# POOL subtracts in pieces of 256 columns, and the first layer's down products are dealt out between the gate set and the value set

**Trace summary.** How to read it: one execution, slowest core, us unless ns; L and a number is a source line. 1 busy time by engine, 2 the same in 40 slices (tenths; PEclk the granted TensorE clock), 3 DMA queues, 4 the chain that set the end, 5 groups by cost and what they waited for, 6 DMA issues and landing times.

```text
span 967.4 us, 15201 instructions
## 1 busy us (share of the span) xinstructions
PE 934.2 (97%) x5512; PEld 887.1 (92%) x5512; DVE 716.8 (74%) x1281; ACT 486.6 (50%) x940; POOL 577.6 (60%) x482
## 2 busy tenths in 40 slices
PE   7989999998988999989999999999999999999998
PEld 5878888887777999989999999999999999999998
DVE  6898666868878888886888987766677665656555
ACT  4766344343424444334444346665767566665642
POOL 2443232243368877876777866676676866666651
PEclk9999999999999899999999999999999999999999
DMA  7632121211112222221222212122223222242211
GB/s 218 202 106 93 64 75 61 91 55 44 66 66 65 67 66 66 67 66 48 68 66 69 69 55 66 61 70 66 66 67 131 76 56 77 66 142 66 67 44 65
DMA packets 39497, 74.89 MB, mean 77 GB/s; under 512 B 4480, under 2 KB 6400, under 8 KB 39424
## 3 DMA queue, kind: packets, MB, share of 16 engines
q1 hardware_dynamic: 38992, 73.51, 24.3%
q10 hardware_dynamic: 432, 0.43, 0.2%
HBM read 69.20 MB, written 4.72 MB: 76 GB/s over the span
## 4 chain that ended last, share of the span: by engine, by line
PE 80%; DVE 12%; issue 3%; ACT 2%; DMA 1%; POOL 1%; SPq 1%; DVEq 0%; ACTq 0%; POOLq 0%
PE bank L659 71%; PE bank L574 3%; PE bank L598 3%; DVE w_lo L1239 2%; DVE acc L1234 1%; PE bank L586 1%; DVE hid L1259 1%; DVE hid L1224 1%; DVE x_lo L1166 1%; DVE acc L1176 1%; PE bank L571 1%; PE bank L609 1%; DMA k_sb<-kT 1%; DVE acc L1085 1%; DVE acc L1161 1%
## 5 line engine op out<-in xcount | busy, mean ns | idle before, releaser
L659 PE MATMUL bank<-x_hi,w_hi 128*128 128x384 f32 (+2 forms) x864 | 295.7, 342 | 6.6 <-DVE u_sb L1224 3.5
L659 PE MATMUL bank<-x_lo,w_hi 128*128 128x384 f32 (+2 forms) x864 | 291.5, 337 | 0.0
L659 PE MATMUL bank<-x_hi,w_lo 128*128 128x384 f32 (+2 forms) x864 | 291.0, 337 | 0.0
L659 PE MATMUL bank<-w_hi,w2o_hi 128*128 128x384 f32 x576 | 194.5, 338 | 4.7 <-DVE acc L1234 4.2
L659 PE MATMUL bank<-w_hi,w2o_lo 128*128 128x384 f32 x576 | 193.0, 335 | 0.0
L659 PE MATMUL bank<-w_lo,w2o_hi 128*128 128x384 f32 x576 | 192.9, 335 | 0.0
L452 POOL TENSOR_TENSOR w2o_lo<-raw_w,w2o_hi 128x512 fp32r<-128x512 f32 x72 | 101.8, 1436 | 143.9 <-ACT w2o_hi L883 143.9
L659 PEld LDWEIGHTS bank<-x_hi,w_hi 128*128 128x128 f32 x864 | 164.2, 190 | 17.8 <-issue 4.6
L659 PEld LDWEIGHTS bank<-x_hi,w_lo 128*128 128x128 f32 x864 | 164.0, 190 | 4.1
L659 PEld LDWEIGHTS bank<-x_lo,w_hi 128*128 128x128 f32 x864 | 164.2, 190 | 3.6
L1234 DVE TENSOR_TENSOR acc<-bank,acc 128x384 f32<-128x384 f32 x248 | 135.5, 553 | 41.7 <-PE bank L659 40.5
(11 more groups left out here) (86 smaller groups left out, 1503.1 us busy)
## 6 DMA issues: line engine op xcount, KB each, us to landing
raw_w<-weights SPq DMA_DIRECT2D x204, 256.0 KB, 2.7
q_sb<-qT SPq DMA_DIRECT2D x15, 288.0 KB, 3.3
k_sb<-kT SPq DMA_DIRECT2D x30, 144.0 KB, 3.5
v_sb<-v_local SPq DMA_DIRECT2D x8, 390.0 KB, 4.8
out<-acc SPq DMA_DIRECT2D x2, 1536.0 KB, 6.5
v_sb<-v_strided SPq DMA_DIRECT2D x8, 325.0 KB, 4.0
out<-acc SPq DMA_DIRECT2D x4, 384.0 KB, 2.4
mask_sb<-consts_bf ACTq DMA_DIRECT2D x1, 224.0 KB, 2.9
```

What stands on the lines that cost most here:

```text
L659: mm = nc.tensor.matmul(ps[:, 0:width], w[:, col:col + P], x, start=(first and p == 0), stop=(last and p == 2), skip_group_check=True)
```

**Starting point.**

| | before |
|---|---|
| time, median of 3 runs | 967.52 us (965.91 to 968.81) |
| the profiled execution's own time | 969.18 us, span 967.4 us |
| granted TensorE clock, mean | 0.989 |
| busy PE, DVE, ACT, POOL | 934.2, 716.8, 486.6, 577.6 us |
| prologue of the attention; chunks; layer 1's rounds; layer 2's rounds | to about 130; to about 290; to about 590; to 967 us |

**Task.**

```python
# attention: batch 4, 8 heads, 576 tokens, head width 64; half of the heads see a
# local window of 32, the others the tokens of their own residue modulo 32
attn = softmax(where(mask, q @ k.T / sqrt(64), -1e9))
x = (attn @ v), heads side by side                  # 2304 x 512
# layer 1: 512 -> 1536 -> 512
xn = x / sqrt(mean(x * x) + 1e-6) * rms_g
g = xn @ w_gate
x = (g * sigmoid(g) * (xn @ w_val)) @ w_out
# layer 2: 512 -> 2048 -> 512
out = square(max(x @ w_in, 0)) @ w_out2             # 2304 x 512
```

**Change tried.** POOL's subtractions of two-dimensional tiles run in pieces of at most 256 columns, one instruction each, and the semaphore is raised by the last; its squares run in halves. A step of layer 1's rounds goes, on TensorE, gate set, first half of the down products of the step before, value set, second half; before it was gate set, value set, both halves. VectorE's adds of the down banks move accordingly, POOL takes the next gate set's weights ahead of the step's down weights, and ACT makes the high parts of the down weights later in the step. VectorE's low parts and sums of the next round's operands run as two halves of 128x384. In the chunks the first round's operands are prepared at chunks 12 to 22 in another spacing, and the second weight set at chunk 21 instead of 22.

```diff
-SET_CHUNK = {20: 0, 22: 1}
-OPERAND_CHUNK = 12
+SET_CHUNK = {20: 0, 21: 1}
+OPERAND_CHUNK = {12: (B11,), 14: (B21, B22), 16: (T1,), 18: (T3,), 20: (T2,), 22: (T4,)}
+TOKEN_CHUNK = {14: T1, 16: T3, 18: T2, 20: T4}
+NARROW = 256
...
             load_set(0)
+            load_set(1)
             load_out(0)
-            load_set(1)
...
# POOL
+            def low_parts(lo, raw, hi):
+                for first in range(0, lo.shape[1], NARROW):
+                    cols = slice(first, min(first + NARROW, lo.shape[1]))
+                    op = nc.gpsimd.tensor_tensor(lo[:, cols], raw[:, cols], hi[:, cols].bitcast(F32), ALU.subtract)
+                return op
...
-                nc.gpsimd.tensor_tensor(lo, raw_w[:, i, :], hi.bitcast(F32), ALU.subtract).then_inc(w_split[i], 1)
+                low_parts(lo, raw_w[:, i, :], hi).then_inc(w_split[i], 1)
...
-                    nc.gpsimd.tensor_tensor(lo, raw, hi.bitcast(F32), ALU.subtract).then_inc(w_split[i], 1)
+                    if len(raw.shape) == 3:
+                        op = nc.gpsimd.tensor_tensor(lo, raw, hi.bitcast(F32), ALU.subtract)
+                    else:
+                        op = low_parts(lo, raw, hi)
+                    op.then_inc(w_split[i], 1)
...
-                nc.gpsimd.tensor_tensor(w2_lo[:, m % 2, 6 * P:], s_raw[:, :, :].rearrange("p s f -> p (s f)"),
-                                        w2_hi[:, m % 2, 6 * P:].bitcast(F32), ALU.subtract).then_inc(s_split, 1)
+                low_parts(w2_lo[:, m % 2, 6 * P:], s_raw[:, :, :].rearrange("p s f -> p (s f)"),
+                          w2_hi[:, m % 2, 6 * P:]).then_inc(s_split, 1)
...
             for n in range(STEPS1):
+                low_in(2 * n + 2)
                 low_out(n)
-                low_in(2 * n + 2)
...
# TensorE, a step of layer 1's rounds
                 for j in range(2):
                     begin_set(2 * n + j, r)
                     end_set(2 * n + j, r)
-                for j in range(2):
                     down2(n - 1, j)
...
# ACT, gated_step
                 copy_first(m)
-                high_out(n)
...
                 copy_first(m + 1)
                 next_operands(n, False)
-                if n:
-                    act.wait_ge(out_done, TILES1 + TILES2 * (n - 1))
+                high_out(n)
...
# VectorE
-            def low_operand(r, e):
+            def low_operand(r, e, k):
                 dve.wait_ge(op_hi_done, OPERANDS * r + e + 1)
                 slot = SLOT[r][e]
-                nc.vector.tensor_tensor(slots_lo[:, slot, :, :], operand(r, e), slots_hi[:, slot, :, :].bitcast(F32),
+                nc.vector.tensor_tensor(slots_lo[:, slot, k, :], operand(r, e)[:, k, :], slots_hi[:, slot, k, :].bitcast(F32),
                                         ALU.subtract).then_inc(op_ready, 1)
...
# VectorE, gated_step, gate half
-                double_silu2(n, 2)
-                double_silu2(n, 3)
+                last = begun_operands(n)[2]
+                for i in range(4):
+                    if n:
+                        add_bank(n - 1, 0, i)
+                    if i < 2:
+                        double_silu2(n, 2 + i)
+                    elif not last:
+                        next_operand(n, True, i - 2)
...
# VectorE, gated_step, value half
-                times_value(n, 2)
-                times_value(n, 3)
-                for i in range(4):
-                    if n:
-                        add_bank(n - 1, 0, i)
-                    low_hidden(n, i)
-                    if i == 1 and begun_operands(n)[2]:
-                        next_operand(n, False)
                 for i in range(4):
                     if n:
                         add_bank(n - 1, 1, i)
-                    if i == 1 and not begun_operands(n)[2]:
-                        next_operand(n, False)
+                    if i < 2:
+                        times_value(n, 2 + i)
+                    else:
+                        low_hidden(n, i - 2)
+                both_halves(n, False)
+                for i in range(2, 4):
+                    low_hidden(n, i)
```

More of the change, by code:

```diff
@@ L491, in squares_of @@
                     pool.wait_ge(squares, done - 1)
-                x = acc[:, u, bass.ds(b * S, S)]
-                nc.gpsimd.tensor_tensor(sq[:, min(u, 1), :], x, x, ALU.mult).then_inc(squares, 1)
+                halves = (slice(0, S // 2), slice(S // 2, S))
+                for half in halves:
+                    x = acc[:, u, b * S + half.start:b * S + half.stop]
+                    op = nc.gpsimd.tensor_tensor(sq[:, min(u, 1), half], x, x, ALU.mult)
+                op.then_inc(squares, 1)
                 if u:
                     pool.wait_ge(squares, done)
-                    nc.gpsimd.tensor_tensor(sq[:, 0, :], sq[:, 0, :], sq[:, 1, :], ALU.add).then_inc(squares, 1)
+                    for half in halves:
+                        op = nc.gpsimd.tensor_tensor(sq[:, 0, half], sq[:, 0, half], sq[:, 1, half], ALU.add)
+                    op.then_inc(squares, 1)
             def low_of_batch(b):
@@ L749, in begin_set @@
                 if begins:
-                    pe.wait_ge(op_ready, OPERANDS * r + OPERANDS - 2)
+                    pe.wait_ge(op_ready, 2 * (OPERANDS * r + OPERANDS - 2))
                 if m > SETS1:
@@ L756, in begin_set @@
                 if begins:
-                    pe.wait_ge(op_ready, OPERANDS * r + OPERANDS - 1)
+                    pe.wait_ge(op_ready, 2 * (OPERANDS * r + OPERANDS - 1))
                 if m:
@@ L772, in end_set @@
                 if m == FIRST_SET[r]:
-                    pe.wait_ge(op_ready, OPERANDS * (r + 1))
+                    pe.wait_ge(op_ready, 2 * OPERANDS * (r + 1))
                 multiply(b, m, A22, r, T4, True, True)
@@ L925, in high_operand @@
                 if e in T_OPS:
-                    act.wait_ge(t_done, 4 * r + T_OPS[e])
+                    act.wait_ge(t_done, 2 * (4 * r + T_OPS[e]))
                 nc.scalar.activation(slots_hi[:, SLOT[r][e], :, :], operand(r, e),
@@ L960, in _ @@
                 hidden_high(c, slot)
+                if c - 1 in SET_CHUNK:
+                    high_sums(SET_CHUNK[c - 1])
                 norm_step(batch - 1, s)
@@ L971, in _ @@
                     high1((part + 1) % 2, 2, part + 1)
-                if 0 <= c - OPERAND_CHUNK < OPERANDS:
-                    high_operand(0, c - OPERAND_CHUNK)
+                for e in OPERAND_CHUNK.get(c, ()):
+                    high_operand(0, e)
                 if c in SET_CHUNK:
                     high_in(SET_CHUNK[c])
-                    high_sums(SET_CHUNK[c])
             first_operands = {0: (B11,), 1: (B22,), 2: (T1,), 3: (T3,)}
@@ L1161, in add_tiles, with combine_tokens @@
                         nc.vector.tensor_tensor(a, ps, a, ALU.add).then_inc(out_added, 1)
-            def low_operand(r, e):
+            def low_operand(r, e, k):
                 dve.wait_ge(op_hi_done, OPERANDS * r + e + 1)
                 slot = SLOT[r][e]
-                nc.vector.tensor_tensor(slots_lo[:, slot, :, :], operand(r, e), slots_hi[:, slot, :, :].bitcast(F32),
+                nc.vector.tensor_tensor(slots_lo[:, slot, k, :], operand(r, e)[:, k, :], slots_hi[:, slot, k, :].bitcast(F32),
                                         ALU.subtract).then_inc(op_ready, 1)
-            def combine_tokens(r, e):
-                done = 4 * r + T_OPS[e] - 1
+            def combine_tokens(r, e, k):
+                done = 2 * (4 * r + T_OPS[e] - 1)
                 if done:
@@ L1174, in combine_tokens @@
                 left, right, kept = {T1: (T3, B11, B11), T3: (B22, T3, B22), T2: (B22, T1, B22), T4: (B21, T2, B21)}[e]
-                dve.wait_ge(op_ready, OPERANDS * r + kept + 1)
-                nc.vector.tensor_tensor(operand(r, e), operand(r, left), operand(r, right),
+                dve.wait_ge(op_ready, 2 * (OPERANDS * r + kept + 1))
+                nc.vector.tensor_tensor(operand(r, e)[:, k, :], operand(r, left)[:, k, :], operand(r, right)[:, k, :],
                                         ALU.subtract).then_inc(t_done, 1)
@@ L1212, in _ @@
                 attention_step(batch, s, 1, drain)
[L1213 to L1217, removed]
+                for e in OPERAND_CHUNK.get(c, ()):
+                    for k in range(2):
+                        low_operand(0, e, k)
+                if c in TOKEN_CHUNK:
+                    for k in range(2):
+                        combine_tokens(0, TOKEN_CHUNK[c], k)
             def combine(m, which, out, bank, other):
@@ L1264, in _, with next_operand @@
             last_ops = {0: (low_operand, B21), 1: (combine_tokens, T1), 2: (combine_tokens, T3), 3: (combine_tokens, T2)}
-            def next_operand(n, middle):
+            def next_operand(n, middle, k):
                 if ROUND_OF[n] + 1 < len(ROUNDS):
@@ L1269, in next_operand, with both_halves @@
                     if last:
-                        low_operand(r, T2 if middle else T4)
```

(20 more changed lines are left out.)

**After the run.** Run time went up by 2.2%.

| | before | after |
|---|---|---|
| time, median of 4 runs | 967.25 us (965.91 to 968.81) | 988.88 us (987.11 to 991.45) |
| ratio, 95% interval | | 1.0225 (1.0196 to 1.0254) |
| granted TensorE clock, mean | 0.989 | 0.979 |
| busy PE, DVE, ACT, POOL | 934.2, 716.8, 486.6, 577.6 us | 936.3, 699.8, 491.2, 630.3 us |

The kernel became slower by 21.6 us. ACT copies the first product of every set out of its bank (tile p_sb), so the starts of that copy cut the trace into parts. The copy of the first gate set came at 289.38 us before and at 287.99 after, the copy of layer 2's first set at 582.26 and 602.93. So layer 1's rounds took 292.9 us and now take 314.9, 22.0 more; the work ahead of them got 1.4 us shorter, and layer 2 with 385.1 and 385.2 us is the same.

A forecast was written before the change was run, and what follows sets the result against it. TensorE was taken to bound the kernel wherever it is fed. Of some 28 us lost (15.5 and 12.6), half was counted on: 967.5 - 14 = 953.5, predicted as 954 us, 8 in 10 between 942 and 968.

The forecast's parts named there:

- The bound: TensorE bounds the kernel where fed, as in layer 2; in layer 1's rounds, 330 to 545 us, it loses 15.5 us.
- VectorE held up by POOL: From 330 to 545 us VectorE is busy 186 us, partly waiting for POOL; pieces of 256 columns shorten POOL's hold.
- POOL pays perhaps 1.8 us a step, inside its 49 idle us: In layer 1's rounds POOL pays perhaps 1.8 us a step, within its 49 idle us of 215.
- The new order gives both turns time: 24 matmuls, 4.2 us, between gate set and value set give VectorE time in both turns; adds to acc spread.
- the forecast's 0.3: VectorE's halved operand work costs about 0.3 us apiece.
- The rival that was named: VectorE's work behind the value set delays the next gate set about 1 us in 12 steps: 979 us; slower 0.17.

**Why the prediction was wrong: a moved load made POOL's idle time a wait that counts.**

The forecast was 954 us, some 14 us faster, with 0.17 for slower; measured were 988.9 against 967.3 us, 1.0225 times the time.

**The main cause.** The change lets POOL make the low parts of a step's down weights after those of the next gate set, and ACT their high parts later. SyncE's queue loads the next down weights ahead of the value set, and may do so only when those low parts are done. So the value set's load started late, POOL stood 49.3 us ahead of its sums between 300 and 560 us, ACT waited for POOL, and the copy that TensorE needs for the next gate set stood behind that work in ACT's program: 29.4 us of waits in 11 steps, where it had been 0.2. With the two loads exchanged in SyncE's queue and nothing else, the changed kernel took 964.0 us instead of 988.9; with only the order of the down weights on POOL and ACT put back, 962.3.

**The bound: right.** The forecast said that TensorE is starved in layer 1's rounds and fed in layer 2's. All of the loss, 22.0 us, fell in the rounds, and layer 2's 385 us did not move.

**VectorE held up by POOL: right; that the size came near is partly luck.** The forecast counted on 14 us from shorter POOL instructions and from the new places of the down products together. With POOL's pieces alone the kernel before took 956.5 us, 11.0 less; the new places, as said below, gave nothing. In layer 1's rounds TensorE's waits for VectorE then fell from 9.4 to 2.8 us, but its waits for ACT and POOL rose by 6.7, so the path of the gain is not the plain one that was forecast, and only in part shown. The hold itself the traces show directly. The small instruction on 96x6 elements that took 1.26 us took 0.69 after. VectorE after, POOL beside it after, and POOL beside it before:

```profile
254.90 0.16 DVE L1124 TENSOR_TENSOR rinv_ms<-rinv_sq,ms 96x6 f32<-96x6 f32 x1
255.10 0.69 DVE L1126 TENSOR_SCALAR correction<-rinv_ms 96x6 f32<-96x6 f32 x1
```

```profile
255.04 3.34 POOL L455 TENSOR_TENSOR w_lo<-raw_w,w_hi 128x256 fp32r<-128x256 f32 x4 [10.93 <-ACT w_hi L900]
```

```profile
257.10 3.80 POOL L452 TENSOR_TENSOR w_lo<-raw_w,w_hi 128x512 fp32r<-128x512 f32 x3 [11.88 <-ACT w_hi L883]
```

That is about the length of one POOL instruction beside it, in both kernels: 1.27 us before, the mean of these three, and 0.84 after, the mean of the four. The product of two SBUF tiles of 128x384 fell from 1079 to 676 ns, not by the pieces alone: with these in the kernel before it takes 846 ns, and with whole rows in the changed order 786. The Trainium skill, page "SBUF — State Buffer", section "Who interferes with whom", says that a VectorE instruction with two SBUF inputs contends with a GpSimd instruction that reads SBUF, that one in a mode that uses two ports contends with GpSimd too, and that the one that comes second is then blocked and not just slowed. The trace agrees: 1079 against 538 ns before, and a wait as long as the other's instruction.

**"POOL pays perhaps 1.8 us a step, inside its 49 idle us": the step that failed.** The size was right: POOL's busy time in layer 1's rounds rose by 19.7 us over 12 steps, 1.6 a step. But the forecast took idle time for slack, and it gave POOL's new order, the next gate set's weights ahead of the down weights, no term at all; that order, with SyncE's queue as it was, is what costs. In the same 215 us POOL was idle for 49 us before and for 45 after, nearly the same; but before it was waiting for ACT with nobody behind it, and after it was waiting for a load that its own late work had held back, with ACT and TensorE behind it. In one step POOL's first sum for a gate set came at 400.88 us and the next at 427.59: 26.7 us, of which 5.8 were the wait for the load. TensorE needs 132 matmuls of 0.173 us, 22.8 us. In such a loop the pieces' added work counts in full: with POOL's subtractions whole again in the changed order the kernel took 978.4 us. So the pieces gain 11.0 us in the old order and cost 10.5 in the new one, and the rest of the change costs 10.9 without them.

**"The new order gives both turns time": not borne out.** This is the down products' new place on TensorE. With TensorE and VectorE put back to the old order and the rest as changed, the time was 987.3 us. With only the order of the down weights put back, so that the new place stays without the wait for the load, layer 1's rounds took 285.5 us, and with POOL's pieces alone in the old order 284.8: no gain, and hardly a cost. The kernel as a whole was 5.7 us slower than with the pieces alone, because the rounds began at 289.85 instead of 283.90 us. That lies in the chunks, where the change moved the preparation of the first operands and of the second weight set and halved VectorE's operand work; which of these costs it was not tried. VectorE's halves were sized rightly: two took 2 x 788 ns where the whole took 1234, 0.34 us more, against the forecast's 0.3.

**The rival that was named: there, but not the cause.** It said that VectorE's work behind the value set would reach the next gate set about 1 us late in each step, 979 us in all. In the changed kernel no wait of TensorE for VectorE's sum of banks stands in the trace. With the order of the down weights put back it did wait for it in the gate set, 9.8 us in 9 waits, about as the rival had it, and yet the kernel took 962.3 us.

**What to carry to other kernels.**

Before work is moved to a later place on an engine, follow the buffer that it frees to the queue that refills it, and look what stands behind that refill in the same queue: a load whose own buffer is free (in one step of the changed kernel from 380.0 us on) can wait behind one whose buffer is not, and went out at 386.7. Idle time is slack only as long as nobody waits for what comes after it: read who waited behind an engine, not its busy share. Two changes that share a loop are measured one at a time: here one of them won 11.0 us alone and lost 10.5 beside the other.

**What the hardware showed beyond this.**

A wait cost TensorE more than its length. After the 2.50 us without matmuls the granted clock fell to 0.50, the 1.2 GHz level, and came back to 2.4 GHz 3.4 us later (stretches of the kernel after: length, busy time of TensorE's matmuls, its weight loads, VectorE, ACT and POOL with their instructions, granted clock, DMA share, GB/s):

```profile
390.00:394.50 4.50, 4.50 (x27) 4.23 (x25) 4.48 (x7) 0.86 (x2) 3.02 (x3) 1.00 0.01 2
...
397.00:400.40 3.40, 3.35 (x10) 3.35 (x11) 2.51 (x5) 0.90 (x2) 3.40 (x5) 0.50 0.48 154
400.40:404.00 3.60, 3.60 (x22) 3.60 (x22) 2.22 (x5) 1.89 (x5) 3.35 (x6) 1.00 0.01 2
```

Ten matmuls started 0.32 us apart there instead of 0.17, some 1.5 us on top of the 2.5. Behind the three shortest of the same kernel's waits for that copy, 1.04, 1.52 and 1.61 us, the granted clock stayed at 1.00. With the down halves back together the same copy made TensorE wait 22.3 us in 18 waits, 1.2 us each in the mean instead of 2.7, and the mean granted clock of the kernel was 0.991 against 0.979.
